# Side work of the second mixture spread later over the last chunk of the first: dot products, expert choice, ranks and indices

**Profiler page.** The page is one execution under the profiler, slowest core; times in us unless marked ns, Lnnn a source line. Parts: engine busy times, 40 slices in busy tenths (PEclk is TensorE's granted clock), DMA queues, the critical chain, the costliest instruction groups (busy, mean ns, idle before and its releaser), DMA issues. The chain is left out here.

```text
span 854.6 us, 12912 instructions
## 1 busy us (share of the span) xinstructions
PE 827.8 (97%) x4527; PEld 740.9 (87%) x4527; DVE 544.0 (64%) x1115; ACT 416.5 (49%) x795; POOL 212.3 (25%) x252
## 2 busy tenths in 40 slices
PE   5889999999999999999999999999999999999997
PEld 4889999898989999898989999888898778888885
DVE  6674675743378786438777645885545775798443
ACT  5774675632346363334646321252345454687441
POOL 6774423411133242214232100001000222121210
PEclk9889999999999999999999999999999999999999
DMA  6444453532244352314434220434631597994400
GB/s 221 147 161 163 138 182 106 169 102 80 74 137 152 120 195 73 103 51 146 137 99 141 94 75 29 144 123 151 248 120 38 188 372 264 385 344 146 143 34 30
DMA packets 51583, 124.40 MB, mean 146 GB/s; under 512 B 5207, under 2 KB 5223, under 8 KB 51376
## 3 DMA queue, kind: packets, MB, share of 16 engines
q1 hardware_dynamic: 47200, 112.90, 38.8%
q0 software_dynamic: 2576, 7.39, 2.4%
q10 hardware_dynamic: 1728, 3.15, 1.0%
HBM read 117.12 MB, written 7.08 MB: 145 GB/s over the span
## 5 line engine op out<-in xcount | busy, mean ns | idle before, releaser
L1626 PE MATMUL bank<-xTh,w1h 128*128 128x384 f32 (+2 forms) x544 | 180.5, 332 | 3.5 <-DVE xTl L1370 2.0
L1628 PE MATMUL bank<-xTh,w1l 128*128 128x384 f32 (+2 forms) x544 | 179.0, 329 | 0.0
L1627 PE MATMUL bank<-xTl,w1h 128*128 128x384 f32 (+2 forms) x544 | 178.9, 329 | 0.0
L1063 ACT ACTIVATE hTh<-bank 128x384 fp32r<-128x384 f32 (+2 forms) x136 | 64.2, 473 | 183.9 <-PE bank L1628 183.7
L1626 PE MATMUL bank<-w2h,hTh 128*128 128x512 f32 x384 | 152.9, 398 | 0.0
L1628 PE MATMUL bank<-w2h,hTl 128*128 128x512 f32 x384 | 150.7, 392 | 0.0
L1627 PE MATMUL bank<-w2l,hTh 128*128 128x512 f32 x384 | 150.2, 391 | 0.0
L1384 DVE SCALAR_TENSOR_TENSOR hTl<-bank,hTh 128x384 fp32r<-128x384 f32 (+2 forms) x136 | 72.0, 531 | 86.9 <-ACT hTh L1063 86.3
L1626 PEld LDWEIGHTS bank<-xTh,w1h 128*128 128x128 f32 x544 | 102.6, 189 | 5.1 <-DVE xTl L1370 2.7
L1627 PEld LDWEIGHTS bank<-xTl,w1h 128*128 128x128 f32 x544 | 102.7, 189 | 0.6
L1628 PEld LDWEIGHTS bank<-xTh,w1l 128*128 128x128 f32 x544 | 102.6, 189 | 0.0
(11 more groups left out here) (236 smaller groups left out, 1526.1 us busy)
## 6 DMA issues: line engine op xcount, KB each, us to landing
ring_a<-w1a SPq DMA_DIRECT2D x52, 512.0 KB, 3.8
ring_a<-w2a SPq DMA_DIRECT2D x52, 512.0 KB, 4.1
ring_b<-w1b SPq DMA_DIRECT2D x28, 512.0 KB, 7.5
raw_qk<-qk SPq DMA_DIRECT2D x48, 256.0 KB, 3.5
ring_b_more<-w2b SPq DMA_DIRECT2D x24, 512.0 KB, 6.1
ring_b<-w2b SPq DMA_DIRECT2D x12, 512.0 KB, 5.7
ring_b_more<-w1b SPq DMA_DIRECT2D x8, 512.0 KB, 5.6
raw_v<-v SPq DMA_DIRECT2D x12, 256.0 KB, 2.7
```

Source lines behind the costliest of these rows:

```text
L1063: eng.activation(hTh[:, f, cols], moe_bank[moe_no["up", u, f] % 3][:, 0:cols.stop - cols.start], ACT.Relu).then_inc(h_hi, 1)
L1626: eng.matmul(o, ah, bh, start=start, stop=False)
L1627: eng.matmul(o, ah, bl, start=False, stop=False)
L1628: return eng.matmul(o, al, bh, start=False, stop=stop)
```

**Timings so far.**

| What | Value |
|---|---|
| median of 3 runs | 855.71 us |
| the profiled execution's own time | 856.37 us |
| its span in the profile | 854.6 us |
| TensorE (PE) busy in the span | 827.8 us, 97% |
| VectorE (DVE) busy in the span | 544.0 us, 64% |
| first use of the last chunk and a little of the second, 521.60 to 555.80 us: PE, DVE busy | 33.65, 27.97 us of 34.20 |
| second use, 555.80 to 588.00 us: PE, DVE busy | 30.57, 24.76 us of 32.20 |
| third use, 588.00 to 622.00 us: PE, DVE busy | 34.00, 17.24 us of 34.00 |
| fourth use, 622.00 to 658.00 us: PE, DVE busy | 36.00, 19.43 us of 36.00 |
| granted TensorE clock in these four stretches | 1.00 |

**Computes.**

```python
x = attn_out.transpose(0, 2, 1, 3).reshape(1536, 512)
p = domain_probs / (domain_probs.sum(-1, keepdims=True) + 1e-09)
for e in range(4):                       # w1 (4, 512, 1024), w2 (4, 1024, 512)
    out += p[:, e:e + 1] * (np.maximum(x @ w1[e], 0.0) @ w2[e])
...
xn = x / (np.linalg.norm(x, axis=-1, keepdims=True) + 1e-06)      # x: the sum above
en = expert_emb / (np.linalg.norm(expert_emb, axis=-1, keepdims=True) + 1e-06)
logits = xn @ en.T / tau
expert_idx = np.argmax(logits, axis=1)
gate_w = probs[np.arange(N), expert_idx]                          # probs: softmax of logits
for e in range(8):                       # w1 (8, 512, 1024), w2 (8, 1024, 512)
    mask = expert_idx == e
    out[mask] = gate_w[mask, None] * (np.maximum(x[mask] @ w1[e], 0.0) @ w2[e])
```

**Patch.** The dot products of the last chunk are spread over 46 half steps and parts instead of 38, so that they reach into the second use. In that use the norms move from up step 2 to 5, the choice from 3 to 6, the count and the pick from up steps 5 and 6 to the first two parts of the first tile, the ranks from part 0 to part 7 of the first tile, `dest_early` from tile 0 part 2 to tile 1 part 1, `slot_early` from tile 1 part 1 to tile 2 part 3, and `ids_early` from tile 1 part 5 to tile 2 part 7. In the third use the turning of the two early slots moves from up steps 3 and 5 to 5 and 7.

```diff
             if routes:
-                if f == 2:
+                if f == 5:
                     yield ("norms", 0, T0)
-                if f == 3:
+                if f == 6:
                     yield ("choose_early",)
-                if f == 5:
-                    yield ("count_early",)
-                if f == 6:
-                    yield ("pick_early",)
-            if EARLY and u + 2 == len(uses) and f in (3, 5):
-                yield ("xs_early", f // 2 - 1)
+            if EARLY and u + 2 == len(uses) and f in (5, 7):
+                yield ("xs_early", f // 2 - 2)
...
                 if routes:
                     if t == 0 and part == 0:
+                        yield ("count_early",)
+                    if t == 0 and part == 1:
+                        yield ("pick_early",)
+                    if t == 0 and part == 7:
                         yield ("rank_early",)
-                    if t == 0 and part == 2:
+                    if t == 1 and part == 1:
                         yield ("dest_early",)
-                    if t == 1 and part == 1:
+                    if t == 2 and part == 3:
                         yield ("slot_early",)
-                    if t == 1 and part == 5:
+                    if t == 2 and part == 7:
                         yield ("ids_early",)
...
-        room = sum(s[0] == "tick" for s in mixture) - 36 if c + 1 < NC else 38
+        room = sum(s[0] == "tick" for s in mixture) - 36 if c + 1 < NC else 46
```

**Outcome.** New time over old: 0.9968, so close to no change.

The changed kernel takes 852.75 us, median of 22 runs; the kernel before, in the same rounds, 855.72 us. The ratio is 0.9968 (95% interval 0.9959 to 0.9977), that is 2.0 to 3.5 us less. The profiled execution took 852.9 us, with a span of 851.2 us against 854.6.

A forecast was written before the change was run, and what follows sets the result against it. TensorE was taken as the bound, VectorE mattering only where its queue makes TensorE stand. 855.7 us less waits of 1.5 and 0.7 us gave 853.5; with 0.2 us allowed, 853.6 us was predicted, range 852.7 to 855.2 us.

The forecast's parts named there:

- The wait for the bank of the third tile: Second use of the last chunk: a product's 1.5 us wait for the bank of the first use's third tile should go.
- Three to four us less ahead of that sum: Four or five dot-product steps come behind the third tile's acc, so 3 to 4 us less stands ahead, twice the wait.
- The wait for e_sent: Product making the early slots: its 0.7 us wait should go, standing ten parts behind its maker instead of seven, 2 us more.
- The count behind the choice: Count follows the choice by four half steps or parts as before, three long; no TensorE wait before, 0.2 us allowed.
- The two waits as separate terms of a sum: Both are TensorE's own waits in an otherwise full stretch, so 1.5 and 0.7 us are each subtracted from 855.7 us.
- the postponed dot products as small delays that are absorbed: They share the first up steps with low halves; a bank is wanted only three products later, so small delays are absorbed.
- The gathers as the strongest way to a slower kernel: Later gathers meeting weight loads, landing 6 us later: TensorE stands some 4 us, time 857.5 us; chance of slower 0.06.
- The sum: Whole kernel: 855.7 - 1.5 - 0.7 = 853.5 us, with 0.2 us allowed; forecast 853.6 us.

**Why the prediction was right, and where it missed.**

The main cause of the faster kernel: in the second use of the last chunk TensorE, which has no other idle time there, lost 2.79 us by waiting for VectorE's side work, and all of it went. That use took 36.83 us before and 34.03 us after, and the other uses are the same within 0.01 us. The measured times moved from 855.72 to 852.75 us.

**The wait for the bank of the third tile: foretold as 1.5 us, to be gone.** Gone, and the mechanism was right: the weighted sum that frees the bank stood on VectorE behind all nine dot products of tile 8, and five of them now come behind it. The size was too small. Measured from start to start the wait cost 1.79 us; 1.50 us was the shown idle time, which begins only at the shown end of the last product.

**Three to four us less ahead of that sum.** The work ahead of it did shrink as foretold: from the start of the first use up to it VectorE was busy 25.80 us instead of 29.39, 3.6 us less. But the sum came only 2.8 us earlier within its use, as VectorE stood idle 0.8 us more ahead of it. The step missed this idling. The load of tile 8 waits for the dot products of tile 7, which were spread out too, and VectorE stood 1.91 us for it instead of 1.50. The rest of the added idling lies earlier, and what it did to the start of the sum was not traced. The 1.2 us of slack that remained were enough. That the idling for the load was part of the cause before is shown by the kernel before with a second buffer for that load: with all dot products where they were, the loss at this bank fell from 1.79 to 0.12 us and the use by 1.62 us.

**The wait for e_sent, the tile from which TensorE makes the early slots: foretold as 0.7 us, to be gone.** Gone; it had cost 0.84 us. With only the user moved ten parts further back and its makers left, it went as well (use 0.79 us shorter), so the distance was the cause. The slack gained was foretold as 2 us; e_sent went from 0.8 us too late to 1.5 us early, 2.3 us.

**The count behind the choice: no wait before, 0.2 us allowed for a new one.** The wrong sign, and the step that read the kernel wrongly. No wait of PE was shown there, but the count started 0.16 us late before, as `hot` was ready only 0.06 us ahead of it, and it starts in time now.

**The two waits as separate terms of a sum, and the postponed dot products as small delays that are absorbed.** The e_sent term is separate: it stayed at 0.84 us when the second buffer had taken the wait for the bank away, and it went with the routing work (norms, choice, count, ranks, indices) alone moved. The other is not, if it is removed by spreading. With the dot products alone spread over 44 steps, the use was only 0.45 us shorter: the 1.79 us saved were met by 1.48 us at the count, 1.3 us more than before, because ScalarE stood 1.52 us at the norms for the last, postponed dot product and the choice came late with them. With the routing work alone moved the use was 1.09 us shorter. 0.45 + 1.09 is 1.54 us, and together they gave 2.80. So the later routing work, which the prediction booked only as a cost at the count, is what made the gain of the spreading collectable. Which of its parts does it, the norms or the choice or the count, was not tested apart.

**The gathers as the strongest way to a slower kernel.** Issued 4 to 5 us later, as foretold, but they landed in 3.5 us and not in up to 6; the turning waited for nothing.

**The sum.** 2.2 us was foretold for the two waits and 2.80 us is what the traces show: 0.29 and 0.14 us too little for the two waits and 0.16 us for the count. The forecast of 853.6 us also does not quite follow from its terms, which give 853.5 us and with the allowance of 0.2 us 853.7. It came within 0.85 us of the measured 852.75 us because both parts of the change were made together; that the gain of one hangs on the other the prediction had not seen, and in that it was lucky. The medians differ by 2.97 us, with 2.0 to 3.5 us as the interval.

**What to carry to other kernels.**

Where one engine is full, measure its stops as the distance between two starts against the usual distance, not by the idle column alone: here that raised 2.18 us to 2.79, and found a stop that the waits did not list. Side work on the helper engines needs two things looked at together: what stands ahead of an instruction that frees a buffer of the full engine, idling for a load included, and how far each result stands ahead of its user. When the first is eased by postponing side work, what hangs on that work comes later while the full engine arrives sooner. Its user must then be moved in the same change, or the gain is handed over to the next wait, as 1.3 of 1.8 us were here. When it is eased by taking out idling, as with the second buffer for the load, the side work comes sooner as well: there the next wait did not grow, and 1.62 us were kept without moving anything else.

**What the runs showed of the hardware that was not expected.**

A gather of 128 rows landed 5.9 us after its issue when issued at 582 to 584 us and 3.5 us when issued at 587 to 588 us in the changed kernel, with the same rows and bytes. The DMA engines' mean busy share in the 8 us from the first gather's issue was 0.80 before and 0.48 after. The other kernels fall into the same two groups: with the dot products alone spread and with the second buffer the gathers were issued at 579.8 to 583.3 us and landed in 5.7 to 7.3 us, at a share of 0.81; with the routing work alone and with the slots alone later they were issued at 587.8 to 589.7 us and landed in 3.4 to 3.5 us, at 0.45 to 0.49. That the other traffic is the reason is likely and was not tested.

ScalarE loads a table for the norms (1.28 us) and the next instruction starts 1.30 us after the load began. That holds in the kernel before (load at 555.79, the norms at 557.09 us) and after:

```profile
561.46 1.04 ACT L1057 CAST w2h<-ring_a 128x1024 fp32r<-128x1024 f32 x1
562.51 1.28 ACT L1089 ACT_TABLE_LOAD   x1
563.81 0.21 ACT L1089 ACTIVATE norm<-xsum 128x9 f32<-128x9 f32 x1
```

The Trainium skill, ScalarE: Activation LUTs, What ACT_TABLE_LOAD costs, gives about 1283 ns for the load and a drain of about 1380 ns with it, about 2.66 us in all for every switch to another set. The 1.28 us of this trace agree with the load. They do not agree with the total: here the switch costs 1.30 us where ScalarE was busy up to the load (its copy of w2h ended at 562.50 us), and the measurement decides.
